# Operand tiles at multiples of 512 bytes, and TensorE's loop over the last layer's rounds written out

### What is the reference?

```python
def _moe_ref(x, w_gate, w_output_gate, w1, w2):
    ...
    for e in range(E):
        mask = e_idx == e
        h = np.maximum(x[mask] @ w1[e], 0.0)          # 512 -> 1024
        ye = h @ w2[e]                                # 1024 -> 512
        out[mask] = gate_w[mask, None] * eom[mask, e, None] * ye

def _moe2_ref(x, w_in, w_out):                        # x 2176 x 512
    h = x @ w_in                                      # 512 -> 2048
    g = np.where(h > 0.0, h, np.exp(np.minimum(h, 0.0)) - 1.0)
    return g @ w_out                                  # 2048 -> 512
```

### What was edited?

The base, `x_row` and with it `xT_at`, `hrow_at`, `hT_at` and `small_at` become multiples of 512 bytes. The tile `h_relu` moves to the place of xT, which is free in the last layer, because the end of the memory would else be passed; `out_rows` takes its former place. TensorE's two rounds of two chunks become a Python loop, so its program holds all five chunks in a line, with constants where the loop had registers; the other engines keep their loops. GpSimd's placing of the global rows is in the kernel before in the same form, and the diff does not touch it.

```diff
-    base = -(-nc.sbuf_base // 64) * 64
+    LINE = 512
+
+    def to_line(at):
+        return -(-at // LINE) * LINE
+
+    base = to_line(nc.sbuf_base)
...
-    xrow, at = place(at, "x_row", [P, DM], F32)
+    xrow, at = place(to_line(at), "x_row", [P, DM], F32)
...
-    assert at <= small_at
+    assert at <= small_at and all(a % LINE == 0 for a in (x_at, xT_at, hrow_at, hT_at, small_at))
...
-    rl, at = place(at, "h_relu", [P, 2, BANK], F32)
+    rl, rl_end = place(xT_at, "h_relu", [P, 2, BANK], F32)
+    assert rl_end <= hrow_at
     ostage, at = place(at, "out_rows", [P, 3, DM], F32)
...
-            chunks_of_last_layer(pe, chunk)
+            chunk(0, 0, 3, 0, (0, 0, 0))
+            for j in range(ROUNDS):
+                chunk(2 * j + 1, 1, 4, 7 * j + 3, (3 * j + 1, 2 * j + 1, 2 * j + 1))
+                chunk(2 * j + 2, 0, 3, 7 * j + 7, (3 * j + 3, 2 * j + 2, 2 * j + 2))
```

### What does the profiler show before the change?

How to read it: one execution, slowest core, us unless ns; L and a number is a source line. 1 busy time by engine, 2 the same in 40 slices (tenths; PEclk the granted TensorE clock), 3 DMA queues, 4 the chain that set the end, 5 groups by cost and what they waited for, 6 DMA issues and landing times.

```text
span 833.5 us, 17225 instructions
## 1 busy us (share of the span) xinstructions
PE 790.6 (95%) x5117; PEld 647.1 (78%) x5118; DVE 431.5 (52%) x1137; ACT 406.7 (49%) x942; POOL 123.8 (15%) x248
## 2 busy tenths in 40 slices
PE   4999999988999999999989999999999899999994
PEld 3676776666888888878878888888899788889993
DVE  2677678687574554583276553334344243443441
ACT  5989997234444544563265544333433343334332
POOL 8343543101111110111100001000100100001001
PEclk9999999999999999999999999999999999999998
DMA  9777675661163563685174011001101100001001
GB/s 190 185 171 176 164 169 171 210 249 51 56 222 107 198 223 110 233 295 168 39 239 126 15 38 39 1 21 31 50 1 39 53 1 1 26 26 51 0 26 39
DMA packets 106209, 87.69 MB, mean 105 GB/s; under 512 B 75508, under 2 KB 77044, under 8 KB 106164
## 3 DMA queue, kind: packets, MB, share of 16 engines
q1 hardware_dynamic: 94212, 67.89, 28.1%
q0 software_dynamic: 8112, 17.57, 6.1%
q10 hardware_dynamic: 3840, 1.62, 0.8%
HBM read 71.59 MB, written 15.20 MB: 104 GB/s over the span
## 4 chain that ended last, share of the span: by engine, by line
PE 85%; ACT 4%; issue 3%; DVE 3%; POOL 2%; DMA 1%; ACTq 1%; POOLq 0%; DVEq 0%
PE ps L1619 23%; PE ps L1609 22%; PE ps L1508 13%; PE ps L1531 12%; PE ps L1520 2%; PE ps L1360 2%; PE ps L1326 2%; PE ps L1283 2%; PE ps L1306 2%; PE ps L1355 1%; PE ps L1490 1%; PE ps L1588 1%; ACT scores L696 1%; DMA x_row<-x_rows,early_rows 1%; ACT weights_hi L706 1%
## 5 line engine op out<-in xcount | busy, mean ns | idle before, releaser
L852 ACT ACTIVATE h_relu<-ps 128x384 f32<-128x384 f32 (+1 forms) x80 | 42.7, 534 | 168.9 <-DVE h_min L1255 164.8
L1609 PE MATMUL ps<-x2T_hi,weights_hi 128*128 128x384 f32 (+1 forms) x320 | 115.0, 359 | 3.7 <-issue 3.0
L1609 PE MATMUL ps<-x2T_hi,weights_lo 128*128 128x384 f32 (+1 forms) x320 | 114.6, 358 | 0.0
L1609 PE MATMUL ps<-x2T_lo,weights_hi 128*128 128x384 f32 (+1 forms) x320 | 114.2, 357 | 0.0
L1619 PE MATMUL ps<-weights_hi,elu_hi 128*128 128x512 f32 x272 | 108.1, 397 | 0.6 <-DVE weights_lo L941 0.6
L1619 PE MATMUL ps<-weights_lo,elu_hi 128*128 128x512 f32 x272 | 107.6, 395 | 0.0
L1619 PE MATMUL ps<-weights_hi,elu_lo 128*128 128x512 f32 x272 | 107.2, 394 | 0.0
L1259 DVE SCALAR_TENSOR_TENSOR h_relu<-h_min,h_relu 128x384 f32<-128x384 f32 (+1 forms) x80 | 48.9, 612 | 90.7 <-ACT h_min L853 90.7
L1255 DVE TENSOR_SCALAR h_min<-ps 128x384 f32<-128x384 f32 (+1 forms) x80 | 48.6, 608 | 77.6 <-PE ps L1609 77.6
L1262 DVE TENSOR_TENSOR elu_lo<-h_relu,elu_hi 128x384 fp32r<-128x384 f32 (+1 forms) x80 | 48.9, 611 | 50.9 <-ACT elu_hi L855 50.9
L660 POOL DMA_INDIRECT out_rows_all<-out_rows,out_rows_numbers x17 | 16.6, 975 | 373.5 <-ACT out_rows L869 371.0
(11 more groups left out here) (260 smaller groups left out, 1454.9 us busy)
## 6 DMA issues: line engine op xcount, KB each, us to landing
stage_a<-in_moe_w SPq DMA_DIRECT2D x64, 256.0 KB, 3.8
stage_b<-in_moe_w SPq DMA_DIRECT2D x48, 256.0 KB, 5.1
y_sorted<-y_row POOLq DMA_DIRECT2D x20, 256.0 KB, 2.4
x_rows<-x_tiles SPq DMA_DIRECT2D x4, 1024.0 KB
expert_raw<-in_moe_w SPq DMA_DIRECT2D x4, 1024.0 KB, 9.1
q_rows<-in_q_l SPq DMA_DIRECT2D x30, 128.0 KB, 3.0
v_windows<-in_v_l SPq DMA_DIRECT2D x15, 256.0 KB, 3.3
k_rows<-in_k_l SPq DMA_DIRECT2D x28, 128.0 KB, 2.9
```

The source lines that it names most:

```text
L852: act.activation(rl[:, f % 2, 0:w], bank(U_B[f % 2], w), ACT.Relu).then_inc(s_rl, 1)
L1609: a = pe.matmul(bank(U_B[f % 2], w), wt[:, k * F2 + f * P:k * F2 + (f + 1) * P], x[:, k, 0:w], start=(k == 0 and x is x2h[z] and wt is wh) ...
```

### How fast was the old version?

| | before |
|---|---|
| median of three runs | 834.67 us |
| the profiled execution's own time, its span | 835.37 us, 833.5 us |
| mean granted TensorE clock | 0.989 of full speed |
| TensorE busy | 790.6 us (95%) |
| VectorE, ScalarE, GpSimd busy | 431.5, 406.7, 123.8 us |
| chain that ended last | PE 85%, ACT 4%, issue 3%, DVE 3%, POOL 2% |

### Did it help?

Faster: a run takes 1.0% less time than it did.

The changed kernel takes 827.15 us (median of 4 runs, 826.9 to 828.69) against 835.25 us for the kernel before beside it (834.33 to 836.52): 8.1 us less, ratio 0.9897, 95% interval 0.9876 to 0.9918.

A forecast was written before the change was run, and what follows sets the result against it. TensorE was taken to bound the kernel where the change acts. Removing the jump's 3.0 us, with addresses likeliest without effect, gave 834.7 - 3.0 = 831.7 us; the stated prediction was 831.5 us, range 814 to 834.

The forecast's parts named there:

- The jump's two gaps lie on the path and come off whole, 3.0 us.: Last layer, TensorE's loop end: idle gaps of 1.32 and 1.68 us, hidden by nothing, vanish when the chunks are written out.
- VectorE's and ScalarE's own jumps stay hidden.: Last layer: both keep their loops, but their chain for a group starts 2.7 us before its result is wanted twice over.
- Written-out code could cost a gap at each of four chunks, 838.5 us.: Last layer, TensorE: loading code four times as long costs 1.7 us per chunk, 6.8 us in all; chance of slower 0.06.
- Nothing in the trace says that the fixed part depends on the start address: likeliest it stays.: Last-layer matmuls: about 0.020 us each is no column's time, 35 us over 1776, and new addresses likeliest leave it.
- The reserve for this case: Last layer: if a third of the 35 us went, 12 us more saved; some such effect about one chance in three.
- The fixed part of 0.020 us: Each last-layer matmul: spacing 0.227 us for 512 columns, against 0.207 us reckoned from 0.052 us per 128 columns.

### Why was the prediction too small: the jump was seen, the addresses were not?

The change made the kernel 8.1 us faster, 835.25 to 827.15 us. The forecast was 3.2 us less, at 831.5 us (its own sum, 834.7 - 3.0, gives 831.7); the direction and the range (814 to 834 us) held, the size of the gain did not. The range reached so low only for an effect of the addresses that the forecast itself left at nothing.

**What set the time.** U and Z are the first and the second product of the last layer. There are two causes, each shown by a run of its own. The main one is the addresses: with them alone, TensorE's loop kept, the kernel took 5.5 us less than before (0.9934). In the expert slots each product of 24 matmuls fell from 5.61 to 5.46-5.49 us, 4.0 us in all, and in the last layer each group of 12 matmuls of Z in the four-tile chunks from 2.77 to 2.72 us; 32 groups at 0.05 us are 1.6 us, and from the first matmul of U to the end that kernel's trace is 1.6 us shorter (401.8 us against 403.4). The other cause is the loop: with TensorE's chunks written out and the old addresses the kernel took 2.5 us less (0.997), and its trace from the first matmul of the last layer on was 3.5 us shorter.

**What about the addresses.** It is not that the tiles start at multiples of 512. With all of them 128 bytes past one the gain is the same (826.18 us, 0.9897 of before), and also with 512 more bytes between the two groups of tiles, the weights, x2T and elu's high part in one and xT, hT and elu's low part in the other (826.27 us, 0.9888). With xT and hT 96 bytes past and the weights at a multiple, or the weights 128 bytes past and xT and hT at a multiple, the products of 24 matmuls are back at 5.58 to 5.61 us (833.36 and 831.41 us). What counts is that the stationary tiles (xT, hT and elu's low part) and the moving weights leave the same remainder by 512. Before, they left 96 and 128. The groups were moved whole, so the rows that the transposes read and that VectorE and ScalarE write moved with them; single tiles were not tried. The trace before points at the matmul's own tiles all the same: in Z the distance between the two matmuls of elu's high part, which had the weights' remainder, was 0.227 us as after the change, and those before and behind the matmul of elu's low part were 0.235 and 0.232 us. Why TensorE minds the difference, no run here shows.

**"The jump's two gaps lie on the path and come off whole, 3.0 us."** Right, and a little small: the interval that holds the jump shrank from 11.67 to 8.16 us, because the 36 matmuls around the gaps also ran 0.5 us slower than the same ones without a jump. The packets of the first instruction queue fell from 28 to 24 (28 with the loop and 24 without it at either set of addresses), and before, one of them came just ahead of each of the two restarts, which reads as code loaded again after the jump.
**"VectorE's and ScalarE's own jumps stay hidden."** Right: in the changed kernel TensorE goes from 656.87 to 665.03 us without idle time, though both others keep their loops.

**"Written-out code could cost a gap at each of four chunks, 838.5 us."** It didn't: no issue gap is left before U's matmuls in the profile after. The code did not become four times as long either: the loop's body holds two chunks and the written-out code four, so it is twice as long, and with fewer packets loaded.

**"Nothing in the trace says that the fixed part depends on the start address: likeliest it stays."** This is the step that failed: a term of 1.6 us in the last layer, and 4.0 us more in the expert slots, was put at nothing. Its ground was that products with operands at 128 and at 96 run alike. By mean duration they do: Z's three products took 397, 395 and 394 ns in the page before, the last of them the one with elu's low part, which started at 96. But matmuls overlap, and by their distances they did not run alike (0.227 us between high-part matmuls, 0.235 and 0.232 us beside the low-part one). The lines that the prediction quotes held the counter-example too: 12 matmuls of 512 columns took 2.72 us in U and 2.77 us in Z. All of U's tiles had one remainder, and U was at that rate all along, before and after; with matching remainders Z takes 2.72 us too. The 0.05 us between two equal pieces of work was the cost of the addresses, in plain sight. The reserve for this case, 12 us from a third of a fixed part of 35 us, was no better: the fixed part was read from U's distances, which the change left as they were, and what went, 0.05/12 = 0.004 us per matmul of Z, had come on top of it. The fixed part of 0.020 us was also read too large: U's group over three tiles is irregular at its start and settles at 0.173 us, not at its mean of 0.175, which leaves 0.227 - 4 x (0.227 - 0.173) = 0.011 us by the same working.

**Where it was looked for.** The sum priced only the last layer's 1776 matmuls. New addresses act wherever the tiles are read, and the 960 matmuls of the expert slots gave 4.0 us, more than the 1.6 us of the last layer.

**A rule that says what is legal does not say what is fast.** The Trainium skill, "SBUF — State Buffer", Operand start alignment, lets an operand start at any multiple of its element size. All six placements here keep to that, and they differ by 2.5% in a product of 24 matmuls (5.61 against 5.47 us).

### What carries over to other kernels?

Where long streams of float32r matmuls over 512 columns set the time, give the stationary and the moving tile start addresses with the same remainder by 512, and look at the distances from one matmul to the next for two equal groups of work that differ by a few per cent. Mean durations hide such a difference. A loop's jump back on the engine that sets the time is worth finding in the chain ("issue", in the first instructions of a round), and writing the rounds out removes it whole. When a change moves addresses, price it over every stage that reads them.

### What did the runs show of the hardware that was not expected?

- The cost of unlike remainders is 0.004 to 0.006 us per matmul (2.77 - 2.72 = 0.05 us over 12, 5.61 - 5.47 = 0.14 us over 24), and most of it is there as soon as one of the two groups is moved, by 96 or by 128 bytes. Remainders 256 apart weren't tried, so the same remainder by 256 may be enough.
- It is not in every matmul. U, whose stationary weights and moving x2T all lie in one group of tiles, took 2.72 us per 12 before and after, and 2.74 us only with that group at 0 and the other at 96; why it paid there stays open. In Z one stationary tile in three stood off the weights before, and Z lost 0.05/12 = 0.004 us per matmul where the products of the slots, off in all three, lost 0.13/24 = 0.005 us.
- A stream needs some matmuls to reach its rate. After the change the slots' second product starts with uneven distances of 0.224 to 0.236 us behind its first matmul and keeps to 0.227 us from its eleventh nearly to its end (medians over 20 slots; before, they are 0.231 to 0.235 us all along). Z in the three-tile chunks, nine matmuls at a time, has distances of 0.224 to 0.236 us after the change too and took about 2.08 us in all kernels, so it gained nothing, while the 27 matmuls of Z in a row at the end of such a chunk went from 6.24 to 6.16 us. That nine are too few to settle is a reading of these traces; no run tested it.
- The granted clock dips in some executions and not in others. After the change (the first fence) it was 0.96 of full speed in 160 to 200 us and 0.91 in 345 to 365 us; with the addresses alone and the loop kept (the second) it was 1.00 in both. The fences show the second window. Columns: window, its length, TensorE busy, clock, DMA share, GB/s.

```profile
345.00:365.00 20.00, 18.09 (x80) 0.91 0.74 231
```

```profile
345.00:365.00 20.00, 18.07 (x88) 1.00 0.78 257
```

Within the second window the clock after the change was 0.50 of full speed, the lower of its two levels (1.2 in place of 2.4 GHz), for 3.4 us (355.44 to 358.84 us). Both kernels come there from the same wait of 1.9 us of TensorE for VectorE's part of the weights, and only one of them dips. The product of 24 matmuls behind the wait, after the change and with the addresses alone:

```profile
354.83 7.37 PE ps L1514 x24
```

```profile
353.11 5.72 PE ps L1514 x24
```

Such a dip costs 7.37 - 5.72 = 1.65 us here, and two of them come to 3.3 of the 3.7 us between the expert slots of the first kernel (262.9 us) and of the second (259.2). That is why two kernels that differ by 3.6 us in the last layer have profiled spans of 825.4 and 825.5 us. The kernel before has both dips as well (0.50 for 3.4 us at 163.5 and at 358.1 us), so its 267.0 us compare with the 262.9. A cause of a few microseconds was therefore read here from like stretches of the traces and from all runs, not from two spans.
